# Token pieces in eight stages, loads and ScalarE copies in another order, in a three-block transformer kernel

## The chip, the cores and the metric

The kernel runs on one core of one Trainium2 chip. The metric is the device time of one execution in microseconds, from the runs shown below; lower is better. In this text PE is TensorE (matrix products and transposes), ACT is ScalarE, DVE is VectorE, POOL is GpSimd and SP is SyncE, which issues most of the DMA transfers.

## What is computed

Three blocks, one behind the other, on 4 batches of 768 positions and 512 channels: a chunked attention with 8 memory keys, a mixing block whose features are turned by a learned angle, and a gated block.

```python
# attention: chunks of 32 queries, 16 keys to the left, 8 to the right, 8 memory keys
scores = scale * np.matmul(q_c, k_full.transpose(0, 1, 3, 2))
a = np.exp(scores - np.max(scores, axis=-1, keepdims=True))
a = a / (np.sum(a, axis=-1, keepdims=True) + 1e-09)
out[:, :, c_start:c_end] = np.matmul(a, v_full)
# mixing block
theta = x @ w_theta
zr, zi = x * np.cos(theta), x * np.sin(theta)
y = np.einsum('ts,bsd->btd', w_tok_r, zr) + np.einsum('ts,bsd->btd', w_tok_i, zi)
u = x + y
x = u + np.maximum(u @ w_ch, 0.0)
# gated block
u, v = halves of gelu(x @ w_in)
v_n = (v - mu) / np.sqrt(var + 1e-06) * g_ln
x = x + (u * (np.einsum('ts,bsd->btd', w_sg, v_n) + b_sg)) @ w_out
```

## The kernel before

Every large product is made of three: each operand is split into a rounded part (`_h`, fp32r) and the rest (`_l`), and h·h, h·l and l·h are summed in PSUM. A split is two instructions: one that rounds, and one that subtracts. Weights are split once, in pieces of 128x512 (256 KB): 4 pieces of `w_theta`, 18 of `w_tok` (`GATE - THETAS`), then the others, which the change does not touch.

A batch is 6 tiles of 128 positions (`TILES`), 24 tiles in all. Each tile n goes through these steps. PE makes `scores(n)`; DVE takes the maximum and subtracts it (`find_max`, `shift`, together `soften`); ACT makes `exps(n)` in the single buffer `a_p`; PE turns it over (`transposes`); ACT copies it to `a_pt` (`copy_pt`); PE makes `values(n)`; DVE divides by the sum (`normalise`), which gives the tile x; PE turns x over (`transpose_x`); ACT rounds and copies it (`round_xT`, `copy_xT`), and DVE, or POOL for later tiles, subtracts (`split_xT`). PE then makes `theta(n)`. ACT finds the whole turns in it (`count_turns`, `round_turns`), DVE takes them off (`reduce_theta`, three instructions, of which the second frees the PSUM bank for the next theta), ACT takes the magnitude (`rest_size`) and then sine and cosine (`sine_cosine`), DVE multiplies them by x (`make_z`), ACT rounds (`round_z`) and DVE subtracts (`split_z`). Exponential and sine use different ACT tables, so a change between them is a table load.

The token mixing of a batch has 8 regions R of 128 channels by 384 positions. Each region sums over the 6 tiles of z, with 6 products a tile. In the first batch PE runs regions 0 to 3 side by side, tile by tile, since z comes tile by tile: `mix_first(i)` is 24 products and waits for token pieces up to 3(i+1) and for z(i). The other regions run one by one, and in slots between their tiles PE does the attention steps of the next batch: transposes and scores behind one tile, values, theta and transpose_x behind another. Those of regions 4 to 7, and of regions 8 and 9, are written out by hand (the "dense slots"). In the later batches, and in the gated block, the order is that of a regular loop.

The order of each engine is the order in which its block of the program is written, with semaphores between engines. An engine does its instructions strictly in that order: where one waits, all that is behind it waits too.

At the start SP issues the transfers of `qk` and `v` tiles (two buffers each; `load_qk(n)` waits for scores(n-2), `load_v(n)` for values(n-2)) and of the four theta pieces, and POOL issues the token pieces. A token piece lies in one of four stages, two in `w_stage` and two in `u_stage`; piece m+4 is issued by POOL once piece m is split. `split_token_piece(m)` is POOL's: it rounds the piece (L482) and subtracts (L484), or, where `by_act(m)` says that ACT rounds it (L1176), it waits for ACT and subtracts. The theta pieces are staged in `zf`, rounded by ACT (L1170) and subtracted by DVE (L827).

```python
            pool.wait_ge(qk_loaded[1], 16)
            for m in range(4):
                load_token_piece(m)
            for m in range(GATE - THETAS):
                split_token_piece(m)
                if m + 4 < GATE - THETAS:
                    load_token_piece(m + 4)
```

PSUM bank 4 holds the transposed probabilities, banks 0 and 1 the scores, 2 and 3 the values (and regions 2 and 3 of the first mixing), 5 and 7 theta.

## Time and profile before

| | before |
|---|---|
| median of 3 runs | 746.23 us (745.97 to 748.7) |
| profiled execution | 749.84 us |
| its span, first to last instruction | 748.1 us |
| PE busy | 712.4 us (95% of the span) |
| DVE / ACT / POOL busy | 373.1 / 294.9 / 124.5 us |
| mean granted PE clock | 0.995 |
| read from and written to HBM | 56.95 and 18.87 MB |

The profiled execution is one of its own, some microseconds above the median; durations are taken from it. PE is near its full share from about 60 us on, so what the other engines do counts where PE stands. The profile lists idle time with the engine or transfer that ended it. A granted clock of 1.0 is 2.4 GHz and one of 0.5 is 1.2 GHz.

### The profile page before, as it was taken

How to read it: one execution, taken by the hardware profiler on the slowest of the kernel's cores; microseconds unless marked ns; L12 is line 12 of the kernel's file. 1: busy time of each engine (PE TensorE's matmuls, PEld its weight loads, DVE VectorE, ACT ScalarE, POOL GpSimd, SP SyncE). 2: the span in 40 equal slices, each digit the busy share in tenths (PEclk: the TensorE clock that was granted, in tenths of full speed). 3: DMA queues.
4: the chain of work that ended last, by engine and by line, in shares of the span. 5: the costliest groups of instructions: out<-in, count | busy, mean ns of one | idle time of the engine just before them, and what ended most of it. 6: DMA issues, size and time to landing. Idle time of an engine off the chain costs nothing.

```text
span 748.1 us, 15885 instructions
## 1 busy us (share of the span) xinstructions
PE 712.4 (95%) x6720; PEld 666.9 (89%) x6720; DVE 373.1 (50%) x656; ACT 294.9 (39%) x474; POOL 124.5 (17%) x128
## 2 busy tenths in 40 slices
PE   3888799969999999999999999999999999999998
PEld 2667788858889898999998999989999899998998
DVE  3578546574454645462267345452554615546153
ACT  3467346855565456551244312133121321223210
POOL 2488801101010001101441000010000200002000
PEclk9999999999999999999999999999999999999999
DMA  8795166525540753226444001020010200200002
GB/s 334 245 321 179 35 207 209 190 63 162 179 143 21 252 162 102 64 65 238 151 126 134 9 1 53 32 84 1 1 64 21 84 0 0 74 11 0 0 0 84
DMA packets 38795, 76.69 MB, mean 103 GB/s; under 512 B 3664, under 2 KB 28240, under 8 KB 38224
## 3 DMA queue, kind: packets, MB, share of 16 engines
q1 hardware_dynamic: 35856, 66.40, 26.7%
q0 software_dynamic: 2880, 9.44, 4.1%
q8 instruction: 45, 0.74, 0.4%
q14 instruction: 14, 0.11, 0.0%
HBM read 56.95 MB, written 18.87 MB: 101 GB/s over the span
## 4 chain that ended last, share of the span: by engine, by line
PE 80%; DVE 4%; ACT 2%; issue 2%; ACTq 0%; DVEq 0%
PE ps L733 16%; PE ps L734 16%; PE ps L735 16%; PE ps L613 7%; PE ps L615 7%; PE ps L614 7%; PE ps L601 2%; PE ps L603 2%; PE ps L602 2%; PE ps L575 2%; PE ps L551 1%; DVE z_l L920 1%; PE ps L586 1%; PE ps L561 1%; ACT z_h L1246 1%
## 5 line engine op out<-in xcount | busy, mean ns | idle before, releaser
L613 PE MATMUL ps<-tok_h,z_h 128*128 128x384 f32 x384 | 133.3, 347 | 5.0 <-POOL tok_l L484 4.0
L615 PE MATMUL ps<-tok_h,z_l 128*128 128x384 f32 x384 | 129.5, 337 | 0.0
L614 PE MATMUL ps<-tok_l,z_h 128*128 128x384 f32 x384 | 129.1, 336 | 0.0
L613 PEld LDWEIGHTS ps<-tok_h,z_h 128*128 128x128 f32 x384 | 72.6, 189 | 8.4 <-POOL tok_l L484 4.3
L614 PEld LDWEIGHTS ps<-tok_l,z_h 128*128 128x128 f32 x384 | 72.7, 189 | 0.6
L615 PEld LDWEIGHTS ps<-tok_h,z_l 128*128 128x128 f32 x384 | 72.5, 189 | 0.0
L1118 DVE SCALAR_TENSOR_TENSOR gt<-ps,g_ln,b_sg 128x384 f32<-128x384 f32 x32 | 19.8, 617 | 95.3 <-PE ps L735 95.3
L536 POOL TENSOR_TENSOR rstd<-veps,minus_half 128x1 f32<-128x1 f32 x24 | 17.6, 734 | 288.3 <-DVE veps L1102 288.3
L733 PE MATMUL ps<-sg_h,v_h 128*128 128x384 f32 x192 | 64.1, 334 | 0.0
L734 PE MATMUL ps<-sg_l,v_h 128*128 128x384 f32 x192 | 64.1, 334 | 0.0
L735 PE MATMUL ps<-sg_h,v_l 128*128 128x384 f32 x192 | 64.1, 334 | 0.0
L507 POOL TENSOR_TENSOR xT_l<-xT_f,xT_h 128x512 fp32r<-128x512 f32 x17 | 21.8, 1284 | 202.3 <-ACT xT_f L1205 186.8
L1428 ACT ACTIVATE gd_h<-gt 128x384 fp32r<-128x384 f32 x32 | 16.8, 526 | 88.1 <-DVE gt L1124 88.1
L1392 ACT ACTIVATE x_h<-x_f 128x384 fp32r<-128x384 f32 x32 | 16.8, 524 | 83.0 <-DVE x_f L1065 83.0
L733 PE MATMUL ps<-u_h,ch_h 128*128 128x384 f32 x128 | 43.0, 336 | 0.3 <-DVE u_l L1046 0.2
L735 PE MATMUL ps<-x_h,wi_l 128*128 128x384 f32 x128 | 42.8, 334 | 0.0
L733 PE MATMUL ps<-x_h,wi_h 128*128 128x384 f32 x128 | 42.8, 334 | 0.0
L734 PE MATMUL ps<-x_l,wi_h 128*128 128x384 f32 x128 | 42.8, 334 | 0.0
L735 PE MATMUL ps<-u_h,ch_l 128*128 128x384 f32 x128 | 42.8, 334 | 0.0
L734 PE MATMUL ps<-u_l,ch_h 128*128 128x384 f32 x128 | 42.8, 334 | 0.0
L735 PE MATMUL ps<-gd_h,wo_l 128*128 128x384 f32 x128 | 42.8, 334 | 0.0
L733 PE MATMUL ps<-gd_h,wo_h 128*128 128x384 f32 x128 | 42.8, 334 | 0.0
(121 smaller groups left out, 1577.0 us busy)
## 6 DMA issues: line engine op xcount, KB each, us to landing
a_qk<-in_qk SPq DMA_DIRECT2D x24, 768.0 KB, 5.4
a_v<-in_v SPq DMA_DIRECT2D x24, 520.0 KB, 5.4
u_o<-xT_dram SPq DMA_DIRECT2D x32, 192.0 KB, 3.4
uT_dram<-u_o SPq DMA_DIRECT2D x32, 192.0 KB, 2.6
u_f<-uT_dram SPq DMA_DIRECT2D x4, 1536.0 KB, 6.8
out<-o_s SPq DMA_DIRECT2D x32, 192.0 KB, 1.9
xT_dram<-xT_f SPq DMA_DIRECT2D x18, 256.0 KB, 2.5
w_stage<-in_tok POOLq DMA_DIRECT2D x10, 256.0 KB, 4.6
```

Of the source, the lines that this page charges most:

```text
L507: nc.gpsimd.tensor_tensor(xT_l[:, :, :], xT_f[:, :, :], hi(xT_h[:, :, :]), ALU.subtract)\
L536: nc.gpsimd.tensor_tensor(rstd[:, i % 2, :], veps[:, i % 2, :], minus_half[:, :], ALU.pow)\
L575: last = nc.tensor.matmul(ps[c * CHUNK:(c + 1) * CHUNK, V_BANK + p, pair * VD:(pair + 1) * VD], a_pt[p * HD:(p + 1) * HD, at_q:at_q + CHUN ...
L613: nc.tensor.matmul(o, z_h[:, s, d], tk_h[:, w], start=(s == 0), stop=False)
L614: nc.tensor.matmul(o, z_h[:, s, d], tk_l[:, w], start=False, stop=False)
L615: last = nc.tensor.matmul(o, z_l[:, s, d], tk_h[:, w], start=False, stop=(s == 2 * TILES - 1))
L733: nc.tensor.matmul(o, sh, mh, start=(k == 0), stop=False)
L734: nc.tensor.matmul(o, sh, ml, start=False, stop=False)
L735: last = nc.tensor.matmul(o, sl, mh, start=False, stop=(k == n - 1))
L1118: ins = nc.vector.scalar_tensor_tensor(out=gt[:, r % 2, :], in0=ps[:, r % 4, 0:TH], scalar=g_ln[:, r % FC:r % FC + 1], in1=b_sg[:, half_of ...
L1392: nc.scalar.activation(x2_h[:, r % DC, half_of(r)], x2_f[:, r % DC, half_of(r)], ACT.Copy)\
L1428: nc.scalar.activation(gd_h[:, r % FC, half_of(r)], gt[:, r % 2, :], ACT.Copy)\
```

## The change

It has five parts.

1. SP issues qk, v, qk, v, qk first and the four theta pieces behind them. POOL's first four token pieces now wait for the third qk tile instead of the second.
2. Token pieces 4 to 7 have stages of their own in `zf` (the cosine halves of tiles 0 to 3). So `tok_loaded` is a ring of eight, pieces 4 to 11 are issued two at a time behind the splits of pieces 0 to 3, and later ones behind piece m-4 as before. `rest_size(0)` to `rest_size(3)`, which write into these halves, wait for the splits of pieces 4 to 7.
3. ACT rounds six token pieces (1, 3, 5, 7, 9, 11) instead of three (2, 5, 8); POOL rounds 12 instead of 15.
4. On ACT, copies of `a_pt` stand ahead of theta roundings at the start, and ahead of magnitudes and sines at tiles 5 and 6. On DVE, splits of z stand one make_z later.
5. PE makes theta(6) in the slot of values(7) and not inside the first mixing. In the dense slots, DVE's `reduce_theta` and `normalise` and ACT's `copy_pt` move ahead of z work.

```diff
+    ASIDE = range(4, 8)
 
     def stage_of(n):
         if n < THETAS:
             return zf[:, 2 * TILES - THETAS + n, :]
+        if n - THETAS in ASIDE:
+            return zf[:, 2 * (n - THETAS - 4), :]
         if n >= GATE or (n - THETAS) % 4 < 2:
             return w_stage[:, n % 2, :]
         return u_stage[:, n % 2, :]
 
+    def place_of(m):
+        return (m, 1) if m < 8 else (m % 4, m // 4)
+
     def by_act(m):
-        return m in (2, 5, 8)
+        return m in (1, 3, 5, 7, 9, 11)
...
-        tok_loaded = ring("tok_loaded", 4)
+        tok_loaded = ring("tok_loaded", 8)
...
             load_qk(0)
             load_v(0)
             load_qk(1)
-            load_theta(0)
-            load_theta(1)
             load_v(1)
-            load_theta(2)
-            load_theta(3)
             load_qk(2)
+            for n in range(THETAS):
+                load_theta(n)
...
             def load_token_piece(m):
-                if m >= 4:
-                    pool.wait_ge(tok_split, m - 3)
-                nc.gpsimd.dma_start(stage_of(n), src[:, cols]).then_inc(tok_loaded[m % 4], 16)
+                place, turn = place_of(m)
+                if turn > 1:
+                    pool.wait_ge(tok_split, place + 1 if turn == 2 else m - 3)
+                nc.gpsimd.dma_start(stage_of(n), src[:, cols]).then_inc(tok_loaded[place], 16)
...
-            pool.wait_ge(qk_loaded[1], 16)
+            pool.wait_ge(qk_loaded[0], 32)
             for m in range(4):
                 load_token_piece(m)
             for m in range(GATE - THETAS):
                 split_token_piece(m)
-                if m + 4 < GATE - THETAS:
+                if m < 4:
+                    load_token_piece(2 * m + 4)
+                    load_token_piece(2 * m + 5)
+                elif 8 <= m and m + 4 < GATE - THETAS:
                     load_token_piece(m + 4)
...
-            mix_first(0)
-            theta(TILES)
-            for i in range(1, TILES):
+            for i in range(TILES):
                 mix_first(i)
...
                             values(n)
-                            if n > LAST_X + 1:
-                                theta(n - 1)
+                            theta(n - 1)
                             transpose_x(n)
...
             def rest_size(n):
                 i = n % TILES
                 act.wait_ge(rest_ready, n + 1)
+                if n < len(ASIDE):
+                    act.wait_ge(tok_split, ASIDE[n] + 1)
...
-                round_token_piece(3 * n - 4)
+                if n == 2:
+                    round_token_piece(5)
+                round_token_piece(2 * n + 3)
             n = TILES - 1
             exps(n)
-            rest_size(0)
-            rest_size(1)
             count_turns(n - 2)
             round_xT(n - 1)
             copy_pt(n)
             round_turns(n - 2)
             copy_xT(n - 1)
+            rest_size(0)
+            rest_size(1)
             rest_size(2)
             exps(TILES)
-            sine_cosine(0)
             count_turns(TILES - 2)
             round_xT(TILES - 1)
+            copy_pt(TILES)
             round_turns(TILES - 2)
-            copy_pt(TILES)
+            sine_cosine(0)
             copy_xT(TILES - 1)
...
             round_z(n - 4)
+            count_turns(n - 1)
             round_z(n - 3)
             round_z(n - 2)
-            take_turns(n - 1)
             copy_pt(n)
+            round_turns(n - 1)
+            exps(n + 1)
+            take_xT(n)
             rest_size(n - 1)
             sine_cosine(n - 1)
```

On DVE the new order of the z work and of the dense slots is this (`n` is `TILES + 1` in the middle lines).

```diff
-            for n in range(2, TILES):
+            make_z(2)
+            for n in range(3, TILES):
                 make_z(n)
-                split_z(n)
-            reduce_theta(TILES)
+                split_z(n - 1)
+            split_z(TILES - 1)
             for R in range(4):
                 take_u(R)
...
             make_z(n + 2)
+            reduce_theta(n + 3)
             split_z(TILES)
             split_z(TILES + 1)
-            reduce_theta(n + 3)
+            take_u(7)
+            make_z(n + 3)
             split_z(TILES + 2)
```

The order on ACT at the start of the program: `a_p` is exps, `theta_h` a theta rounding, `a_pt` the copy, `xs_first` and `x_first` the two passes over the transposed x, `tok_h` a token rounding. Before:

```order
L1170 ACTIVATE theta_h<-zf 128x512 x2
L1187 ACTIVATE a_pt<-ps 128x512
L1180 ACTIVATE a_p<-a_p 128x512
L1170 ACTIVATE theta_h<-zf 128x512 x2
L1195 ACTIVATE xs_first<-ps 128x512
L1187 ACTIVATE a_pt<-ps 128x512
L1205 ACTIVATE x_first<-ps 128x512
```

and now:

```order
L1198 ACTIVATE a_pt<-ps 128x512
L1191 ACTIVATE a_p<-a_p 128x512
L1206 ACTIVATE xs_first<-ps 128x512
L1180 ACTIVATE theta_h<-zf 128x512 x2
L1198 ACTIVATE a_pt<-ps 128x512
L1180 ACTIVATE theta_h<-zf 128x512 x2
L1216 ACTIVATE x_first<-ps 128x512
L1187 ACTIVATE tok_h<-w_stage 128x512
L1187 ACTIVATE tok_h<-u_stage 128x512
```

Both first copies of `a_pt` moved ahead of theta roundings (the second one ahead of two of the four), and two token roundings now stand ahead of the third exponential.

The order on DVE in the first mixing: `z_l` is split_z, `zf<-zf,x_first` make_z, the three rows on `ps` and `zf` reduce_theta, `a_max` and `a_p` the softmax of tile 7. Before, from split_z(0) on:

```order
L920 TENSOR_TENSOR z_l<-zf,z_h 128x1024
L911 TENSOR_TENSOR zf<-zf,x_first 128x1024
L925 TENSOR_TENSOR xT_l<-ps,xT_h 128x512
L898 SCALAR_TENSOR_TENSOR ps<-zf,ps 128x512
L901 SCALAR_TENSOR_TENSOR zf<-zf,ps 128x512
L904 TENSOR_SCALAR zf<-zf 128x512
L853 TENSOR_REDUCE a_max<-ps 128x8
L920 TENSOR_TENSOR z_l<-zf,z_h 128x1024
L861 TENSOR_TENSOR a_p<-ps,a_max 128x2x4x64
L911 TENSOR_TENSOR zf<-zf,x_first 128x1024
L920 TENSOR_TENSOR z_l<-zf,z_h 128x1024
L911 TENSOR_TENSOR zf<-zf,x_first 128x1024
L920 TENSOR_TENSOR z_l<-zf,z_h 128x1024
```

and now:

```order
L928 TENSOR_TENSOR z_l<-zf,z_h 128x1024
L906 SCALAR_TENSOR_TENSOR ps<-zf,ps 128x512
L909 SCALAR_TENSOR_TENSOR zf<-zf,ps 128x512
L912 TENSOR_SCALAR zf<-zf 128x512
L919 TENSOR_TENSOR zf<-zf,x_first 128x1024
L933 TENSOR_TENSOR xT_l<-ps,xT_h 128x512
L861 TENSOR_REDUCE a_max<-ps 128x8
L928 TENSOR_TENSOR z_l<-zf,z_h 128x1024
L869 TENSOR_TENSOR a_p<-ps,a_max 128x2x4x64
L919 TENSOR_TENSOR zf<-zf,x_first 128x1024 x2
L928 TENSOR_TENSOR z_l<-zf,z_h 128x1024
L919 TENSOR_TENSOR zf<-zf,x_first 128x1024
L928 TENSOR_TENSOR z_l<-zf,z_h 128x1024
```

reduce_theta(5) and make_z(1) changed places, and from make_z(2) on a make_z stands between a make_z and its split.

The order on DVE at the end of region 7, from make_z(9) on; `u_o` is take_u(7). Before:

```order
L911 TENSOR_TENSOR zf<-zf,a_x 128x1024
L920 TENSOR_TENSOR z_l<-zf,z_h 128x1024 x2
L898 SCALAR_TENSOR_TENSOR ps<-zf,ps 128x512
L901 SCALAR_TENSOR_TENSOR zf<-zf,ps 128x512
L904 TENSOR_SCALAR zf<-zf 128x512
L920 TENSOR_TENSOR z_l<-zf,z_h 128x1024 x2
L911 TENSOR_TENSOR zf<-zf,a_x 128x1024
L920 TENSOR_TENSOR z_l<-zf,z_h 128x1024
L931 TENSOR_TENSOR u_o<-ps,u_o 128x384
```

and now:

```order
L919 TENSOR_TENSOR zf<-zf,a_x 128x1024
L906 SCALAR_TENSOR_TENSOR ps<-zf,ps 128x512
L909 SCALAR_TENSOR_TENSOR zf<-zf,ps 128x512
L912 TENSOR_SCALAR zf<-zf 128x512
L928 TENSOR_TENSOR z_l<-zf,z_h 128x1024 x2
L939 TENSOR_TENSOR u_o<-ps,u_o 128x384
L919 TENSOR_TENSOR zf<-zf,a_x 128x1024
L928 TENSOR_TENSOR z_l<-zf,z_h 128x1024 x3
```

reduce_theta(10) moved ahead of the splits of z(6) and z(7), and take_u(7) and make_z(10) ahead of three splits.

## Rows read from the trace of the kernel before

**Rows 1.** Windows: busy us (instructions) per engine, granted PE clock, DMA share, GB/s.

```profile
23.40:28.70 5.30, 5.30 (x13) 4.03 (x14) 0.54 (x1) 0.63 (x1) 0.28 (x1) 1.00 0.74 247
28.70:54.00 25.30, 22.82 (x595) 18.60 (x594) 19.07 (x37) 17.09 (x31) 18.85 (x18) 1.00 0.84 278
...
63.20:87.20 24.00, 23.96 (x132) 22.98 (x132) 19.42 (x17) 15.63 (x23) 22.51 (x15) 1.00 0.22 63
...
91.20:94.40 3.20, 3.20 (x10) 3.20 (x11) 0.37 (x1) 0.00 (x0) 0.00 (x0) 0.51 0.63 180
...
152.50:157.00 4.50, 4.48 (x13) 3.60 (x14) 0.34 (x1) 4.10 (x6) 0.00 (x0) 0.64 0.01 4
...
178.00:748.00 570.00, 565.84 (x4256) 539.90 (x4255) 269.13 (x500) 195.43 (x327) 52.37 (x59) 1.00 0.22 72
```

**Rows 2.** PE's waits, whole span: line and releaser, us in total, times, longest.

```profile
PE ps L575 <- ACT a_pt L1187: 5.9, 4, 2.7
PE ps L613 <- POOL tok_l L484: 4.0, 1, 4.0
PE ps L586 <- DVE a_x L887: 3.6, 3, 1.9
PE ps L601 <- DVE zf L901: 3.0, 1, 3.0
```

**Rows 3.** Timeline of the start: start us, us, instruction, idle time before it.

```profile
6.49 4.99 SPq L326 DMA_DIRECT2D a_qk<-in_qk  x2
...
12.30 1.19 PE L575 MATMUL ps<-a_v,a_pt 64*32 64x65 f32 x64 [1.20 <-ACT a_pt L1187]
...
18.99 1.17 PE L551 MATMUL ps<-a_qk 64*32 64x64 f32 x63 [1.90 <-DMA a_qk<-in_qk]
...
22.14 1.20 DVE L827 TENSOR_TENSOR theta_l<-zf,theta_h 128x512 fp32r<-128x512 f32 x1
...
23.39 0.79 PE L601 MATMUL ps<-theta_h,xs_first 128*128 128x512 f32 x1 [2.34 <-DVE theta_l L827]
```

**Rows 4.** Timeline from step 6 to the first product of the mixing.

```profile
53.59 1.28 ACT L1233 ACT_TABLE_LOAD   x1
...
57.82 1.21 DVE L911 TENSOR_TENSOR zf<-zf,x_first 128x1024 f32<-128x1024 f32 x1
...
58.33 0.86 PE L575 MATMUL ps<-a_v,a_pt 64*32 64x65 f32 x64 [2.67 <-ACT a_pt L1187]
...
63.20 0.41 PE L613 MATMUL ps<-tok_h,z_h 128*128 128x384 f32 x1 [0.62 <-DVE z_l L920]
```

**Rows 5.** Tile `w_stage` until 95 us: ns min/median/max, starts; last, landing of its transfers.

```profile
L473 POOL DMA_DIRECT2D w_stage<-in_tok x10: 557/596/724, 8.6 to 74.9; - x10
L484 POOL TENSOR_TENSOR tok_l<-w_stage,tok_h x10: 1262/1292/2067, 17.7 to 89.8; 128x512 fp32r<-128x512 f32 x10
L482 POOL TENSOR_SCALAR tok_h<-w_stage x8: 1483/1508/2461, 16.2 to 88.3; 128x512 fp32r<-128x512 f32 x8
L1176 ACT ACTIVATE tok_h<-w_stage x2: 633/638/644, 37.3 to 46.4; 128x512 fp32r<-128x512 f32 x2
...
DMA to landing us min/median/max: 3.0/4.6/8.4
```

**Rows 6.** Timeline: POOL's split of token piece 2.

```profile
32.56 1.28 POOL L484 TENSOR_TENSOR tok_l<-u_stage,tok_h 128x512 fp32r<-128x512 f32 x1 [8.87 <-ACT tok_h L1176]
```

**Rows 7.** Chain of waits in the first mixing: start us, us, what.

```profile
93.76 0.32 PE ps L614
...
94.59 0.17 PE ps L614
```

**Rows 8.** Timeline of VectorE in the first mixing: make_z(4), split_z(4).

```profile
77.92 2.32 DVE L911 TENSOR_TENSOR zf<-zf,x_first 128x1024 f32<-128x1024 f32 x1
81.36 1.23 DVE L920 TENSOR_TENSOR z_l<-zf,z_h 128x1024 fp32r<-128x1024 f32 x1 [1.12 <-ACT z_h L1246]
```

**Rows 9.** Timeline of VectorE ahead of theta(11).

```profile
148.39 2.66 DVE L920 TENSOR_TENSOR z_l<-zf,z_h 128x1024 fp32r<-128x1024 f32 x2 [4.13 <-ACT z_h L1246]
```

More of the change, by code:

```diff
@@ L477, in split_token_piece @@
                 _, _, h, l, cols = PIECES[n]
-                pool.wait_ge(tok_loaded[m % 4], 16 * (m // 4 + 1))
+                place, turn = place_of(m)
+                pool.wait_ge(tok_loaded[place], 16 * turn)
                 if by_act(m):
@@ L934, in _ @@
             soften(0)
-            split_theta_piece(0)
             find_max(1)
@@ L938, in _ @@
             shift(1)
+            split_theta_piece(0)
+            split_xT(0)
             split_theta_piece(1)
+            find_max(2)
             split_theta_piece(2)
-            split_xT(0)
-            find_max(2)
-            normalise(1)
             split_theta_piece(3)
             shift(2)
+            normalise(1)
             split_xT(1)
@@ L952, in _ @@
                 split_xT(n - 1)
+            reduce_theta(TILES - 2)
             make_z(0)
-            reduce_theta(TILES - 2)
             normalise(TILES)
             split_z(0)
+            reduce_theta(TILES - 1)
             make_z(1)
             split_xT(TILES)
-            reduce_theta(TILES - 1)
             find_max(TILES + 1)
@@ L972, in _ @@
             normalise(n)
-            make_z(n - 1)
+            reduce_theta(n - 1)
             soften(n + 2)
@@ L976, in _ @@
             normalise(n + 1)
+            make_z(n - 1)
             reduce_theta(n)
@@ L990, in _ @@
             make_z(n + 2)
+            reduce_theta(n + 3)
             split_z(TILES)
             split_z(TILES + 1)
-            reduce_theta(n + 3)
+            take_u(7)
+            make_z(n + 3)
             split_z(TILES + 2)
             split_z(TILES + 3)
-            make_z(n + 3)
             split_z(TILES + 4)
-            take_u(7)
             n = 2 * TILES
-            reduce_theta(n - 1)
             soften(n + 1)
             normalise(n)
+            reduce_theta(n - 1)
+            soften(n + 2)
             make_z(n - 1)
+            normalise(n + 1)
             split_z(n - 1)
-            soften(n + 2)
-            normalise(n + 1)
             reduce_theta(n)
@@ L1174, in round_token_piece @@
                 _, _, h, _, cols = PIECES[n]
-                act.wait_ge(tok_loaded[m % 4], 16 * (m // 4 + 1))
+                place, turn = place_of(m)
+                act.wait_ge(tok_loaded[place], 16 * turn)
                 nc.scalar.activation(h[:, cols], stage_of(n), ACT.Copy).then_inc(tok_hi_act, 1)
@@ L1253, in _ @@
             exps(0)
+            copy_pt(0)
+            exps(1)
+            round_xT(0)
             round_theta_piece(0)
             round_theta_piece(1)
-            copy_pt(0)
-            exps(1)
+            copy_pt(1)
             round_theta_piece(2)
             round_theta_piece(3)
-            round_xT(0)
-            copy_pt(1)
             copy_xT(0)
+            round_token_piece(1)
+            round_token_piece(3)
             act.wait_ge(consts_ready, 4)
@@ L1290, in _ @@
             round_z(0)
-            count_turns(TILES - 1)
+            take_turns(TILES - 1)
             round_xT(TILES)
-            round_turns(TILES - 1)
             rest_size(3)
@@ L1300, in _ @@
             round_z(2)
-            count_turns(TILES)
             rest_size(5)
@@ L1304, in _ @@
             round_z(3)
-            round_turns(TILES)
             sine_cosine(5)
@@ L1312, in _ @@
             copy_pt(n)
-            rest_size(n - 1)
-            sine_cosine(n - 1)
             exps(n + 1)
+            take_turns(n - 1)
             take_xT(n)
-            copy_pt(n + 1)
-            exps(n + 2)
-            take_turns(n)
-            take_xT(n + 1)
-            for n in range(TILES + 3, 2 * TILES):
+            for n in range(TILES + 2, 2 * TILES):
                 copy_pt(n)
@@ L1333, in _ @@
             round_z(n - 4)
+            count_turns(n - 1)
             round_z(n - 3)
             round_z(n - 2)
-            take_turns(n - 1)
             copy_pt(n)
+            round_turns(n - 1)
+            exps(n + 1)
+            take_xT(n)
             rest_size(n - 1)
             sine_cosine(n - 1)
-            exps(n + 1)
-            take_xT(n)
+            copy_pt(n + 1)
             round_z(n - 1)
-            for R in range(REGIONS + 1, NR - REGIONS):
+            exps(n + 2)
+            take_turns(n)
+            take_xT(n + 1)
+            rest_size(n)
+            sine_cosine(n)
+            for R in range(REGIONS + 2, NR - REGIONS):
                 b, r = R // REGIONS, R % REGIONS
```

## The prediction

> **What bounds the kernel now.** I read the kernel first by windows cut at the changes of stage, then by TensorE's waits, then by the timeline at each of those waits. From 178 us to the end TensorE is busy 565.84 of 570 us [rows 1]: nothing before that point is worth more there than the time by which it ends earlier, and no edit shortens that work. So the change can win only idle time and half-rate time ahead of 178 us. The reader is to see four losses there: the start (until the first `theta` at 23.39 us), the softmax steps (25.3 us with 22.82 busy), the wait of 4.0 for the last token piece at the head of tile 5 of the first mixing, and one of 3.0 ahead of `theta(11)` [rows 1 to 3]. After each of the last two the granted clock reads about half: 0.51 for 3.2 us, 0.64 for 4.5 us [rows 1], so each wait costs more than its length. I call "step n" TensorE's transposes(n), scores(n+1), values(n), theta(n-1) and transpose_x(n).
>
> **Part 1, the start.** Before, the third `qk` tile is issued at 6.49 us behind four theta pieces and beside four token pieces that GpSimd issues, and scores(2) waits 1.90 us for it until 18.99; values(0) waits 1.20 us for a copy of `a_pt` that stood behind two theta roundings on ScalarE [rows 3]. After, SyncE has qk, v, qk, v, qk and then the theta pieces, GpSimd's first token pieces wait for that third qk tile, and both softmax copies stand ahead of theta roundings. Both waits go: 1.9 + 1.2 = 3.1, and scores(2) starts at 15.9. From its start to the first `theta` it was 4.4 us before (18.99 to 23.39). I keep the 4.4: behind the first two theta roundings now come copy_pt(1), then the other two (0.64 each, as a token piece of the same size [rows 5]), and VectorE's four splits, of which the last took 1.20 us with GpSimd at work [rows 3]. So theta(0) starts at 20.3: **-3.1**. What is late next is VectorE's fourth split. Bounds: -1.2 if qk(2) comes no sooner (issued at 6.49, in at 18.99: 12.5 us to land [rows 3]), -1.4 if the theta pieces, now last in line, land 1.7 us too late, -3.6 if GpSimd does not stretch the last split. The 12 products of theta(0) filled the 5.3 us window to 28.70, against 24.0 - 120 x 0.175 = 3.0 for theta(6) inside the window to 87.20 [rows 1, 7]; I leave them at the slow rate, since TensorE stands as much before them, and -2.3 more is the other end.
> The row shows qk(2) landing last of a crowd that two queues issued. The Trainium skill (DMA: Bandwidth & Descriptors, Queues, rings and completion order) says an engine serves the queues that have work in turn, a packet each; by it the four token pieces on the other queue delayed qk(2), and by it holding them back gives the full 1.9.
>
> **Part 2, steps 1 to 5.** The window has 25.3 - 22.8 = 2.5 us of idle. Of the four waits for `a_pt`, 5.9 together, 1.20 is values(0), 2.67 values(6), and 2.0 are left [rows 2 to 4]: 1.1 at values(4), whose copy stood behind two magnitudes (rest_size) on ScalarE, and 0.8 at step 12 (part 5). The 1.1 goes (the magnitudes now follow the copy), and of the other 1.4, issue waits that may come back, I take 1.0: **-2.1**. Against it: ScalarE rounds six token pieces and not three, 0.64 each [rows 5]. Three more are 1.9 us of ScalarE in a stage where it is busy 17.09 of 25.3 us, so they hide, if the piece is there. Whoever waits behind is exps(n+1), and TensorE behind that. Pieces land 3.0 to 8.4 us after their issue (median 4.6), and GpSimd spends 1.5 on a rounding, 1.3 on a split and 0.6 on an issue [rows 5]: with piece 0 in at 20, pieces 6 and 7 are issued near 26.6 and land at 30 to 31, ScalarE comes to piece 7 near 29.4, and exps(3) is needed at 32. That is 1 us of slack, the same at pieces 9 and 11. Bounds: -2.5, and +3 if the slack is missed by 2 us in two steps.
> The four aside stages lie in tiles 0 to 3 of `zf`, so rest_size(0) to (3) now wait for splits 5 to 8. Pieces 4 to 7 are split near 34 to 40 by the same arithmetic; rest_size(0) comes at 45. Nothing, while that lead of 5 us or more lasts.
>
> **Part 3, step 6 to the first mixing.** Before: a table load at 53.59 and two sines ahead of the copy, so values(6) waits 2.67 us, and the first product comes at 63.20, after 0.62 more for `z_l` [rows 4]. Let T be the end of theta(4) (54.0 before). After: copy at T+1.7, load of 1.28 until T+3.6, sines until T+4.85, make_z(0) 1.2 until T+6.1 (reduce_theta(4) is done before it), normalise(6) until T+7.2, round_z(0) behind the second pair of sines until T+7.6, split_z(0) 1.23 until T+8.9. TensorE's 2.67 us wait therefore turns into two, for x(6) and for z(0): 8.9 against 9.2, **-0.3**. Bounds -2 and +1.
>
> **Part 4, the first mixing (six tiles of 24 products).** A product takes 0.17 to 0.18 in the chain, 0.32 at the low clock, so a tile is 4.2 us [rows 7]. GpSimd is what ends it: its last split is over at 91.1, and TensorE stands 4.0 us for it and then runs 10 products in 3.2 us, where 10 x 0.17 would do: 1.5 [rows 1, 2, 7]. After, three GpSimd roundings of 1.5 less, no 8.9 us of standing for ScalarE's rounding of piece 2 [rows 6], and eight pieces in flight: 18 pieces at 2.8 plus 0.6 us per issue, less 6 x 1.5, from 20 us, end at 72 to 78. The 18th is needed at 57 + 5 x 4.2 = 78 or later. Gone: -4.0 - 1.5. What comes last next is the z chain. Before it was serial: make_z 2.32, 1.1 of waiting for round_z, split 1.23, together 4.6 us a tile [rows 8]. Now a make_z stands between a round_z and its split: 2.32 + 1.23 = 3.6, under 4.2. But z(1) comes late once: behind take_turns(5) (which waits for round_z(0)), reduce_theta(5), make_z(1), split_xT(6) and find_max(7), at T+14.5 to T+15.5, where TensorE is ready at T+13.2; and z(2) another 0 to 2.2 late. I take 1.8 + 1.1 = +2.9: **-2.6**. theta(6) itself (3.0) only moves. Bounds -4.2 and -1.0, and +1.5 more if the clock falls.
> The row shows make_z at 2.32 us with GpSimd at work and 1.21 where it is not hit [rows 4, 8]. The Trainium skill (SBUF — State Buffer, Who interferes with whom) makes that an exclusive lock: with two SBUF inputs VectorE stands until GpSimd's instruction ends. By it each make_z next to GpSimd costs up to one GpSimd instruction, and once GpSimd is through, near 75, only 1.2.
>
> **Part 5, the dense slots.** (a) theta(6) now stands between values(7) and transpose_x(7), over normalise(7): one wait for `a_x` goes, 1.2 of the 3.6 in the view. (b) reduce_theta(10) stood behind two z splits of 2.66 us on VectorE, which waited for ScalarE; it now goes ahead of them. theta(11) waited 3.0 for it, and then took 4.5 instead of 3.0: -3.0 - 1.5 [rows 1, 2, 9]. Next behind it is z(8) for region 8, at about T' + 5.5 against a need at T' + 7.5 (T' the end of region 7). (c) At step 12, 0.8 for `a_pt` and 1.9 for `a_x` came from round_z and reduce_theta(11) ahead of them [rows 2]; now the copy and normalise(12) come first, and 0.3 is left: -2.5. Sum **-8.2**; bounds -9.5 and -4.5.
>
> **Sum.** -3.1 - 2.1 - 0.3 - 2.6 - 8.2 = -16.3. The profiled execution has a span of 748.1 and a time of 749.84; less 16.3 it is 733.5. The median of the runs is 746.23, 3.6 under it: 746.23 - 16.3 = **729.9**.
>
> **Rivals.**
> A, ScalarE's token roundings hold the exponentials. For it: the slack of 1 us, and DMA busy 0.84 of the softmax window already [rows 1]. Against: between 24 and 27 us little is in flight after the start has drained. If two to three steps lose 3 us each, +6 to +9, and 1 to 2 for a lower clock: 737 to 741. Chance 0.16.
> B, the z chain and the clock. The two waits before the first mixing and the one at z(1) come close together; the clock fell after 4.0 and after 3.0 us of standing. If it falls, +1.5, and with every make_z at 2.32 another +2 to +3: 733 to 735. Chance 0.16.
> C, slower than before. Token pieces land 4 us late in each of the steps 2 to 5: TensorE stands 4.0 at every exps and restarts at half clock (1.5), 4 x 5.5 = 22, the 2.1 of part 2 lost too: 729.9 + 24.1 = 754. It decides from the point where pieces take over 9 us to land in mid-stage; the longest of the `w_stage` pieces is 8.4 [rows 5], in the crowded start. Chance 0.03.
> D, the change does less than it says: qk(2) comes no sooner and the theta pieces later, part 1 is -1.2, the z waits at their upper bounds, the slots at -4.5: 746.2 - 6 = 740. Chance 0.06.
> Forecast as worked out, 725 to 733: 0.59.
>
> **How the numbers follow.** Range 723 to 740: the forecast, a faster theta(0) (2.3) at its lower end, B, most of A and D. Outside stay C, the far end of A and what would be under 723 (0.16 together). A measurement here can tell about 0.5%, 3.7 us, from no change: faster means under 742.5. Only C and the worst of A are not: faster 0.93, same 0.04, slower 0.03.
>
> **What would show it.** The first theta product at 20 to 21 us; no wait for `a_qk` after the first; token splits over before 78; no TensorE wait for `tok_l`; new ones for `x` and `z_l` of 1 to 2 us near 55 to 65; theta(11) right behind region 7 at a clock of 1.0; steps from 178 on unchanged. A wait for `a_p` in steps 2 to 5 would be A, a clock near 0.5 in the first mixing B.

## The result and the profile after

The changed kernel takes **739.03 us** (median of 4 runs, 738.81 to 739.43) beside 747.47 for the kernel before on the same chip (4 runs, 745.97 to 749.06): a ratio of 0.9883 [0.9855, 0.9911], 8.4 us less. 16.3 less was forecast, twice what came; the forecast of 729.9 also stood on a median of before that was 1.2 lower. The profiled execution has a span of 737.4 us (before 748.1; a second profile of the kernel before, taken later, 746.0). Since spans differ between executions, both are in the ledger. Each term is a difference of times on TensorE; theta(6), 3.0 us, is counted with the slots, as in the prediction.

| part | before | before, again | after | forecast | measured against one / the other |
|---|---|---|---|---|---|
| 1: start of theta(0) | 23.4 | 21.3 | 19.7 | -3.1 | -3.7 / -1.6 |
| 2: from there to the end of theta(4) | 30.6 | 29.9 | 34.6 | **-2.1** | **+4.0 / +4.7** |
| 3: on to the first mixing | 9.2 | 9.7 | 8.8 | -0.3 | -0.4 / -0.9 |
| 4: first mixing (before, with theta(6)) | 33.8 | 33.8 | 28.9 | -2.6 | -1.9 / -1.9 |
| 5: on to the end of theta(12) | 80.6 | 80.7 | 74.8 | -8.2 | -8.8 / -8.9 |
| sum | | | | -16.3 | -10.7 / -8.6 |

The windows of after, cut as in [rows 1] (us, busy us and instructions of PE, PEld, DVE, ACT and POOL, granted clock, DMA share, GB/s): theta(0); steps 1 to 5; from there to the first mixing; the mixing; the slots with theta(12); the rest.

```profile
19.70:25.10 5.40, 5.38 (x13) 4.16 (x14) 1.54 (x4) 1.78 (x3) 5.31 (x6) 0.50 1.02 371
25.10:54.40 29.30, 24.32 (x595) 19.71 (x594) 18.48 (x37) 17.62 (x32) 27.43 (x27) 0.93 0.81 268
54.40:63.20 8.80, 6.19 (x153) 4.68 (x151) 7.95 (x12) 8.74 (x14) 7.97 (x7) 1.00 1.01 364
63.20:92.10 28.90, 27.25 (x146) 26.70 (x147) 19.20 (x19) 13.96 (x20) 10.49 (x7) 0.94 0.19 63
...
92.10:166.90 74.80, 74.57 (x1231) 64.85 (x1231) 47.95 (x72) 54.90 (x74) 8.76 (x8) 1.00 0.58 188
167.00:737.00 570.00, 566.17 (x4258) 540.14 (x4256) 269.37 (x500) 195.70 (x327) 52.47 (x59) 1.00 0.22 72
```

The last row is the last of [rows 1]: 566 busy of 570 us, unchanged. The slots are now almost without idle time (74.57 of 74.80). Steps 1 to 5 have 2.5 us more of idle time than before (5.0 against 2.5) and 1.5 us more of busy time (24.32 against 22.82, with the same number of products), at a granted clock of 0.93. TensorE's waits show which idle time this is, beside [rows 2]:

```profile
PE ps L562 <- DMA a_qk<-in_qk: 5.1, 1, 5.1
PE ps L586 <- issue: 4.7, 2, 3.2
PE ps L572 <- ACT a_p L1191: 3.0, 2, 2.4
PE ps L624 <- DVE z_l L928: 2.5, 2, 1.7
PE ps L597 <- DVE a_x L895: 2.2, 2, 1.8
PE ps L562 <- issue: 1.6, 1, 1.6
```

The four waits for `a_pt`, the 4.0 for `tok_l` and the 3.0 for `zf` of [rows 2] are gone, and `a_qk` is waited for only once, by scores(0). New is a wait of 4.7 us in two pieces in `values` (L586) with nothing that releases it: "issue". It is the largest loss after the first transfer, and here it is in the timeline of TensorE, with the 1.6 of the last row above, which is of the same kind and cuts scores(2) behind its 17th product (then values(2) and values(3), scores(4) between):

```profile
16.78 0.94 PE L562 MATMUL ps<-a_qk 64*32 64x64 f32 x46 [1.58 <-issue]
...
27.07 0.81 PE L586 MATMUL ps<-a_v,a_pt 64*32 64x65 f32 x59
29.41 0.31 PE L586 MATMUL ps<-a_v,a_pt 64*32 64x65 f32 x5 [1.54 <-issue]
...
33.49 0.86 PE L562 MATMUL ps<-a_qk 64*32 64x64 f32 x64
34.44 0.63 PE L586 MATMUL ps<-a_v,a_pt 64*32 64x65 f32 x37
38.23 0.45 PE L586 MATMUL ps<-a_v,a_pt 64*32 64x65 f32 x27 [3.16 <-issue]
```

A group of 64 small products is cut in the middle, where all of its data is there. The kernel before has such a cut of 1.0 us at the same 37th product of values(3). Around the longer one, in windows with their granted clock:

```profile
34.00:36.00 2.00, 0.97 (x68) 0.67 (x60) 1.22 (x2) 2.00 (x4) 2.00 (x2) 1.00 1.15 399
36.00:38.30 2.30, 0.07 (x9) 0.07 (x14) 0.00 (x0) 0.08 (x1) 2.22 (x3) 1.00 0.85 336
38.30:43.00 4.70, 4.70 (x39) 3.66 (x39) 3.38 (x7) 0.63 (x1) 4.62 (x4) 0.64 0.66 194
```

From 36.0 to 38.3 TensorE, VectorE and ScalarE all stand. After it theta(2) takes 4.6 us instead of 3.0 and the clock reads 0.64 over a window that begins at 1.2 GHz: 1.6 us more. What TensorE waits for stands in the table of DMA queues. Between 35.5 and 37.5 us (packets, MB, share of the 16 engines' time):

```profile
q1 hardware_dynamic: 150, 0.49, 68.6%
q0 software_dynamic: 83, 0.25, 32.5%
q8 instruction: 1, 0.02, 3.0%
```

A queue of the kind "instruction" brings one packet (16.4 KB; 45 packets and 0.74 MB in the whole span). It starts at 35.8 and keeps its engine 0.96 us (3.0% of 16 x 2 us), and TensorE goes on at 38.23, 2.4 later. In the kernel before the packet starts at 35.7 and TensorE goes on at 38.05, 2.4 later too. So the theory that the experiments start from: **TensorE's instructions come in blocks by DMA**; where it runs through a block faster than the next one arrives, it stands. Two things are then open: whether the *place* of the block's end in the stream of instructions makes the wait, or the *load* on the DMA engines, which carry the token pieces.

The traces of all kernels of this document bear the theory out in two ways. They have 48 such issue waits of TensorE ahead of the first mixing. In 45 of them TensorE goes on 2.2 to 2.6 us after the start of an instruction packet; in the other three it is 3.1 to 3.4, and there the packet itself took 1.7 to 2.1 us instead of about 1. And the waits stand at few places: behind the 221st, 475th, 601st, 728th, 854th, 981st or 1107th product in TensorE's records, to within one, that is, 126 or 127 apart or twice that, whatever the products are and whatever was put in ahead of them.

### The profile page after: what moved, and what is told of

It reads as the page before. It is cut to its first block, busy times and chain, and to the rows that moved or that the text cites. A ratio compares the mean times of both kernels' runs of the same rounds, so it can differ in the third digit from the quotient of the medians.

```text
span 737.4 us, 15894 instructions
## 1 busy us (share of the span) xinstructions
PE 711.7 (97%) x6720; PEld 666.5 (90%) x6720; DVE 372.2 (50%) x656; ACT 299.4 (41%) x479; POOL 116.0 (16%) x125
## 4 chain that ended last, share of the span: by engine, by line
PE 89%; DVE 4%; ACT 3%; issue 3%; DMA 1%; DVEq 0%; ACTq 0%
PE ps L741 16%; PE ps L742 16%; PE ps L743 16%; PE ps L624 8%; PE ps L626 8%; PE ps L625 8%; PE ps L612 4%; PE ps L614 3%; PE ps L613 3%; PE ps L586 2%; PE ps L562 2%; PE ps L572 1%; PE ps L597 1%; DVE z_l L928 1%; DVE zf L919 1%
```

## Experiments

Ratios are to the kernel before on the same chip with a 95% interval; "after" is the changed kernel. "Issue waits" are TensorE's in scores, values and theta of steps 1 to 6. Experiments 1 to 4, 5 to 8, 9 to 12 and 13 to 16 share a chip each; the medians of the kernel before on these chips differ by up to 0.7 us. Waits are read in one profiled execution of each kernel.

**1. One token piece a split instead of two.** Less is in flight in the steps.

```diff
-                if m < 4:
-                    load_token_piece(2 * m + 4)
-                    load_token_piece(2 * m + 5)
-                elif 8 <= m and m + 4 < GATE - THETAS:
+                if m + 4 < GATE - THETAS:
```

> The changed kernel, but GpSimd issues one token piece (m+4) behind each split m, as the kernel before did, instead of two behind each of the first four; stages, roundings and all orders stay. Between 28 and 38 us one or two pieces fewer are in flight. Theory F (TensorE's 'issue' waits in values(2) and values(3), 1.54 and 3.16 us, are its instructions arriving by DMA behind data transfers): the two together fall from 4.7 us to 1 to 3 us, the half-rate time behind the second goes, and the kernel is 2 to 4 us faster than the changed one (735 to 737 where that has 739.0). Rival G (the waits belong to the place in TensorE's instruction stream and the pace at which it is used, whatever else moves): they stay within 0.5 us of 1.5 and 3.2, and the time stays at 739. Rival H (single issue starves the splits): token splits end later than 74 us and TensorE waits for tok_l, slower by 1 to 4 us.

Measured: 742.02, 0.9918 [0.9899, 0.9938], 3 us slower than the change and not 2 to 4 faster. Its waits:

```profile
PE ps L569 <- ACT a_p L1188: 8.6, 2, 6.1
...
PE ps L583 <- issue: 1.3, 1, 1.3
```

Of the 4.7 us in `values` 1.3 are left, yet exps(3) now stands behind a token rounding whose piece is late, and TensorE 6.1 us behind that: rival A's mechanism, which the second piece a split keeps away. Since TensorE itself was held there, just ahead of values(3), the smaller issue wait says little on the load.

**2. The same number of transfers, four of them thin.**

```diff
+                if 8 <= m < 12:
+                    thin = slice(cols.start, cols.start + 32)
+                    nc.gpsimd.dma_start(stage_of(n)[:, 0:32], src[:, thin]).then_inc(tok_loaded[place], 16)
```

> The changed kernel, but token pieces 8 to 11 are loaded only 32 columns wide out of 512 (the rest of the stage keeps what an earlier piece left), so about 1 MB of transfers leaves the stretch from 29 to 38 us and no instruction of any engine moves. It leaves part of the token weights out. Theory F: the issue wait of 3.16 us in values(3) falls to under 1.5 us, the half rate behind it (theta(2) took 4.6 instead of 3.0 us) goes, and the kernel is 3 to 5 us faster than the changed one. Rival G: the wait stays at 3.2 us and the time within 1 us of 739.

Measured: 737.83, 0.9863 [0.984, 0.9887], some 1 us faster where 3 to 5 were expected; it leaves out most of four token pieces. Issue waits 0.30 and 2.63 in `values`, theta(2) still at half clock. Pieces 8 to 11 are not what makes most of the wait: from 30 to 36 us the DMA engines stay about 0.9 busy without them.

**3. VectorE's order at the end of region 7 put back** (part 5b alone undone).

```diff
-            reduce_theta(n + 3)
             split_z(TILES)
             split_z(TILES + 1)
+            reduce_theta(n + 3)
```

> The changed kernel with one edit of part 5 undone: reduce_theta(10) stands behind the splits of z(6) and z(7) on VectorE again. By the prediction's part 5(b) theta(11) waits some 3 us for it again and then runs at the low clock for 1.5 us: 4.5 us slower than the changed kernel, 743.5. Rival: the splits no longer wait for ScalarE there, or z(8) was what came last all the time, and the difference is under 1.5 us.

Measured: 743.64, 0.9944 [0.9926, 0.9963], 4.6 over after's median. The wait is back:

```profile
PE ps L612 <- DVE zf L909: 2.9, 1, 2.9
```

In the profiled execution (745.05) theta(11) then takes 2.3 us longer than in the changed kernel, at the low clock. That is 5.2 there, and 4.6 by medians: the mechanism of part 5b, and its 4.5, are confirmed.

**4. The first transfers in the old order** (part 1's loads undone).

```diff
             load_qk(1)
+            load_theta(0)
+            load_theta(1)
             load_v(1)
+            load_theta(2)
+            load_theta(3)
             load_qk(2)
-            for n in range(THETAS):
-                load_theta(n)
...
-            pool.wait_ge(qk_loaded[0], 32)
+            pool.wait_ge(qk_loaded[1], 16)
```

> The changed kernel with part 1's transfers undone: SyncE issues the theta pieces between the first qk and v tiles again and GpSimd's token pieces wait for the second qk tile only; the orders on ScalarE and VectorE stay new. By the prediction's part 1: scores(2) waits about 1.9 us for qk(2) again, the first theta product comes at 21.5 to 23 us instead of 19.7, so 2 to 3 us slower than the changed kernel (741 to 742). Theory F adds that token pieces then come 3 us sooner, so that transfers and instruction arrivals meet elsewhere: the issue waits in values(2) and values(3) change by more than 0.5 us. Rival G: they stay at 1.5 and 3.2 us.

Measured: 736.56, 0.9854 [0.9832, 0.9876], no slower than after, where 2 to 3 us were expected. theta(0) starts at 23.03 (after 19.72), since scores(2) waits 2.44 for its tile. But theta(5) starts at 57.5 against 56.9: 3.3 us ahead at the start is 0.6 at the end of the steps. Its issue waits in `values`:

```profile
PE ps L588 <- issue: 2.6, 1, 2.6
```

One instead of two, and theta(2) loses 1.1 us to the low clock instead of 1.6. So most of what part 1 wins at the start is given back as time in which TensorE waits for instructions, or runs slower behind that.

**5 and 6. Place against load.** Both leave ScalarE two token roundings, so that pieces can come late without holding an exponential (`return m in (1, 3)`). 5 also issues pieces 4 to 11 only behind values(3); 6 leaves the issues as they are.

```diff
-                if m < 4:
-                    load_token_piece(2 * m + 4)
-                    load_token_piece(2 * m + 5)
+                if m == 3:
+                    pool.wait_ge(pv_ready, 4)
+                    for k in range(4, 12):
+                        load_token_piece(k)
```

> The changed kernel, with ScalarE rounding only token pieces 1 and 3, and GpSimd issuing pieces 4 to 11 only once values(3) is over, so that none of their transfers is in flight from 24 to 38 us. It is compared with the next kernel, which differs in the hold alone. Theory F (data transfers delay the arrival of TensorE's instructions): the issue waits in values(2) and values(3) fall to 0 to 0.5 and 0.5 to 1.2 us, against 0.3 to 1.5 and 2.6 to 3.4. Rival G (place in the instruction stream alone): unchanged at about 1 and 3 us. Splits then end late, near 90 us, so the total is 3 to 8 us slower than the changed kernel by both.

> The changed kernel, with ScalarE rounding token pieces 1 and 3 only and GpSimd the other sixteen; loads as in the changed kernel. Four GpSimd roundings of 1.5 more: splits end near 80 instead of 74 us. By the prediction's part 4 TensorE needs the last at 79 to 80, so the time stays within 1.5 us of the changed kernel's 739. Rival: exps(3) and exps(4) no longer stand behind token roundings and steps 2 to 4 get faster by 1 us or more.

Measured: 743.35, 0.9942 [0.9922, 0.9962] and 738.54, 0.9887 [0.9866, 0.9908]. The issue waits in `values`, of 5 and then of 6:

```profile
PE ps L587 <- issue: 2.4, 2, 1.3
```

```profile
PE ps L586 <- issue: 4.1, 2, 3.7
```

In values(3) that is 1.27 with no token piece under way and 3.73 with them: there the load adds 2.5, and 1.3 stands without it. At the other places it is the other way round: values(2) waits 1.15 in 5, where at most 0.5 was expected, and 0.39 in 6, and scores(6) waits 1.45 in 5 while 6 has 0.48 in scores(7). All together from theta(0) on it is 3.9 and 4.6. So the load matters at the one place where the wait is longest; that it matters in general is not shown. The first mixing begins at 59.8 in 5 and at 62.3 in 6. 5 is slower all the same since `tok_l` is waited for again (4.95) in the mixing.

**7 and 8. The place moved by small products.** If a block ends at a fixed number of instructions, products put in ahead of it move the wait. In theta(0), in its third group, 48 or 24 products of `ident` with itself into a free bank:

```diff
+                    if n == 0 and c == 2:
+                        for _ in range(48):
+                            nc.tensor.matmul(ps[0:CHUNK, H_BANK, 0:KEYS], ident[0:HD, 0:CHUNK], ident[0:HD, 0:KEYS],
+                                             start=True, stop=True)
```

> The changed kernel with 48 small products of the identity (64x32 by 64x64, into a PSUM bank that is free) put into the middle of theta(0). They compute nothing that is used; they move every later place in TensorE's instruction stream by 48 products, at a cost of 0.7 to 1.0 us there. If the waits in values(2) at product 59 and in values(3) at product 37 are arrivals of a block of some 127 products that is asked for about 100 products ahead (theory G, the place), they move to values(2) at product 11 and scores(4) at product 53, where 3 us of theta products lie between asking and needing: both fall to under 1 us, the half rate of theta(2) goes, and the kernel is 3 to 5 us faster than the changed one (734 to 736). Theory F alone (transfers, wherever the place is): the waits stay at 1.5 and 3 us in sum 4 to 5, at other instructions, and the kernel is 0.5 to 1 us slower.

> The same with 24 small products. By theory G the first place moves to values(2) at product 35, with no theta product between asking and needing, so its wait stays (1 to 2.5 us); the second moves to values(3) at product 13, with some 8 theta products between, so its wait falls from 3.2 to 0 to 1.5 us: 1 to 3 us faster than the changed kernel. Theory F alone: waits of 4 to 5 us in sum, as in the changed kernel, 0.5 us slower.

Measured: 746.4 (739.57 to 749.88), 0.9964 [0.9936, 0.9993] and 739.66 (735.48 to 743.84), 0.9911 [0.9876, 0.9946]. The products cost more than the 0.7 to 1.0 us expected: each has two records in the trace, and issued to one place of the array they took 0.11 us a record in 7, where TensorE ran at half rate all through theta(0), and 0.06 in 8, 10.3 us for 48 and 2.9 for 24. For 7 that is more than all it loses. The waits moved: in 8 (24 products, 48 more records) there is none in values(2) or values(3), and one of 2.4 behind the 51st product of values(6) (the expectation of 10 calls that place values(5)); in 7 there are three, 1.1 in theta(2), 2.2 in values(4) and 2.2 in values(5). Neither kernel is faster than the change, and the runs of 8 spread from 735.5 to 743.8, its profile being of the fastest.

**9 and 10. The same, cheap.** 16 or 24 products, each at another place of the array.

```diff
+                    if n == 0 and c == 2:
+                        for k in range(16):
+                            at_c, at_p = k % 8 // 2, k % 2
+                            nc.tensor.matmul(ps[at_c * CHUNK:(at_c + 1) * CHUNK, T_BANK + at_p, 0:KEYS], ...
```

> The changed kernel with 16 small products of the identity in the middle of theta(0), spread over the quarters of the array as the score products are, so that they cost about 0.5 us at half rate there. Such a product has two records in the trace: later places move by 32 records. Theory G (a block of some 127 records of TensorE's stream is asked for about 100 ahead): the places move from values(2) at 59 and values(3) at 37 to 27 and 5; the first keeps 0.5 to 1.5 us of wait, the second has none, and the one of the sixth block falls inside theta(5), where none is seen. So 3 us faster than the changed kernel, 735.5 to 737. If what the pads in the run before brought came by chance (its runs spread from 735.5 to 743.8), this one lies at 739.

> The same with 24 cheap products, 48 records, the shift of the run before without its 2.9 us of cost in theta(0). Theory G: no issue wait in values(2) and values(3), as there, one of about 2.4 us in values(5) at record 51 again, all theta products of steps 2 to 5 at the high clock; 2 to 4 us faster than the changed kernel, 735 to 737. Theory F alone (load, not place): as the changed kernel, 739 to 740.

Measured: 736.65, 0.9871 [0.9845, 0.9897] and 737.27, 0.9883 [0.9862, 0.9905]. TensorE's timeline of 10, values(2), values(3) and values(6):

```profile
27.12 0.86 PE L586 MATMUL ps<-a_v,a_pt 64*32 64x65 f32 x64
...
32.71 0.86 PE L586 MATMUL ps<-a_v,a_pt 64*32 64x65 f32 x64
...
51.39 0.74 PE L586 MATMUL ps<-a_v,a_pt 64*32 64x65 f32 x51
54.36 0.34 PE L586 MATMUL ps<-a_v,a_pt 64*32 64x65 f32 x13 [2.22 <-issue]
```

values(2) and values(3) run whole, and thetas 1 to 3 take 3.0 each. With more work put in, the issue waits from theta(0) on fall from 4.5 to 4.7 us in the changed kernel to 1.7 in 9 and 3.5 in 10, and the first mixing begins at 58.9 and 59.4 instead of 63.2: where a block ends decides how long TensorE stands. It is not that TensorE was later there: values(2) begins at 27.1 in 10 and in the changed kernel, as the clock rises about 1.5 us sooner in theta(0) of 10, which pays for the added products. But a block ends every 127 records or so (64 for a scores or a values group, 12 for theta). The next ends then fall into theta(4) and values(6) in 10 (1.3 and 2.2, with theta(5) at the low clock behind the second) and into scores(5) and theta(5) in 9 (0.5 and 1.2), and the z chain is what comes late (3.49 for `z_l` in 10). By medians 2.4 and 1.8 us of gain over the change are left, but by their ratios (0.9871 and 0.9883, beside 0.9883) a gain in time is not shown for either.

**11. Experiment 10 with the first transfers in the old order**, as in 4.

> The same 24 cheap products together with the old order of the first transfers. If those transfers matter only through where the issue waits fall, then without these waits the new order is worth its 3.3 us of an earlier theta(0), and this kernel is 2 to 4 us slower than the one before it. If the time is set from the z chain on, whose start depends on ScalarE and VectorE and not on theta(0), the two are within 1 us.

Measured: 739.13, 0.9892 [0.9871, 0.9913], 1.9 over 10 by medians. The two intervals overlap for the most part. In the traces theta(0) starts 2.5 us later than in 10, the first mixing 1.9 later, and it ends 2.5 later, with the same issue waits (1.1 and 2.0). So with the two waits out of the way the start that the new transfers win is passed on, which in 4 it was not; its worth in time, about 1.9, is not clear of the noise.

**12. Part 5 alone**, on the kernel before: theta(6) in step 7, and DVE's and ACT's order of the slots as changed.

```diff
-            mix_first(0)
-            theta(TILES)
-            for i in range(1, TILES):
+            for i in range(TILES):
                 mix_first(i)
...
```

> The kernel before with part 5 of the change alone: theta(6) in the slot of values(7), and the orders of VectorE and ScalarE from there to theta(12). By the prediction: -8.2, of which the 3.0 of theta(6), that leave the first mixing, are not seen, since tile 5 still waits for the last token split at 91 us; so 5.2 us faster than the kernel before, 742.8 where that has 748.0. Rival: without theta(6) ahead of it TensorE waits longer for tokens and z and runs longer at half clock, and 3 us or less are left.

Measured: 740.58, 0.9912 [0.989, 0.9933]: -6.7 against the shared median of before, 747.26. The wait for `tok_l` (4.0) is still there, those for `zf` and the two longer ones for `a_x` are gone.

**13 and 14. Both kernels again**, with a second profile of each.

> The kernel before, once more, with a profile of its own. In the run of part 5 alone, whose start is the same program, scores(2) began at 17.1 us without a wait for qk(2) and theta(0) at 21.0, where the profile of before had a wait of 1.90 and 23.4. Theory S (that wait comes and goes from one execution to the next): theta(0) at 21 to 22 us here and a span of 743 to 746. Rival: part 5's kernel moved code or transfers, and this one shows 1.9 us and 23.4 again, with a span of 748.

> The changed kernel, once more, on the chip of the two below. Waits in values(2) 0.3 to 1.6 and in values(3) 2.6 to 3.7 us, 0.987 to 0.990 of the kernel before.

Measured: 747.27, 0.999 [0.9969, 1.0011] and 739.56, 0.9881 [0.9854, 0.9908]. The steps of before, again, and its issue wait in `values`:

```profile
25.90:51.20 25.30, 22.11 (x594) 18.07 (x593) 20.54 (x37) 17.18 (x31) 19.24 (x18) 1.00 0.87 286
```

```profile
PE ps L575 <- issue: 2.0, 1, 2.0
```

In this execution scores(2) waits 0.2 us for its tile, not the 1.9 of [rows 3], and in 12, which starts like before, not at all. The changed kernel's issue waits are 0.45 and 3.71 this time, 4.2 together, with theta(2) at 5.1 us. A fourth one, 0.3, is in scores(6).

**15. The fastest that follows from it**: two roundings for ScalarE (6) and 16 cheap products (9).

> ScalarE rounds token pieces 1 and 3 only, and 16 small products stand in the middle of theta(0): the two edits that alone gave 738.5 and 736.7. Additive: no long issue wait in steps 2 and 3, z(1) about 1 us sooner than in the changed kernel, 735 to 736.5, the fastest of all so far. Rival: GpSimd's last split then comes too late, since TensorE arrives 3 us sooner at the mixing, and waits for tok_l: 738 or more.

Measured: **734.85** (733.59 to 737.88, 6 runs), 0.9837 [0.9806, 0.9868], 4.7 us under the changed kernel of 14 on the same chip (ratio 0.9881 [0.9854, 0.9908]; the ends of the two intervals overlap). Its longest waits behind the first transfer:

```profile
PE ps L630 <- DVE z_l L934: 2.4, 1, 2.4
PE ps L618 <- issue: 1.9, 1, 1.9
```

The first mixing begins at 57.6 instead of 63.2.

**16. The change without part 5**: parts 1 to 4 alone.

> The changed kernel without part 5: theta(6) back inside the first mixing and the old order from there to theta(12), so parts 1 to 4 alone. If the parts add up, it is what part 5 leaves of the change: 8.4 - 6.7 = 1.7 us faster than the kernel before, 745.5. By the prediction's sum parts 1 to 4 alone were worth 8.1 plus the 3.0 of theta(6) that part 5 counts against them: 11 us, 736. Theta(6) in the mixing also covers the wait for z(1) of 1.7 us, so up to 2 us more than additive: 743.5 to 745.5.

Measured: 745.92 (740.61 to 748.85, 12 runs), 0.9977 [0.9954, 1.0], -1.8. With 12 it makes 8.5, and the whole change 8.4: within the noise the halves add up, and four fifths of the gain is the slots'. By the prediction's sum parts 1 to 4 alone were worth 11 us. Its runs spread over 8 us; why is open.

## Which step of the prediction failed, and which held

**What bounds the kernel** held: nothing behind theta(12) changed, and all of the gain is idle time and half-rate time ahead of it.

**Part 2 is the step that failed**: "of the other 1.4, issue waits that may come back, I take 1.0". The rest of it held. No exponential waits for a rounding in steps 2 to 5, the 1.1 for `a_pt` is gone (it stood ahead of values(5), where the prediction says values(4)), and rest_size(0) to (3) wait for nothing. But the issue waits were no residue that can go away. They are blocks of instructions on their way: 1.0 us in `values` before, 4.7 after, plus 1.6 of half clock behind the longer one, and -1.1 for `a_pt`. This makes +4.2 where -2.1 was written, and the bound of +3 stood on another cause. 8 to 10 move the waits by moving the place, 5 and 6 show what the token transfers add in values(3) (1.3 without, 3.7 with them), and 4 shows the waits take back what the start wins. The profile had the row that should have warned: an issue wait in the middle of a group of equal products, with all data there, in a window with DMA at 0.84 [rows 1], into which the change then puts more transfers.

**Part 1** came out at 19.7 (forecast 20.3), and part of that agreement is luck. scores(2) starts at 14.85 and not at 15.9, but from there to theta(0) it is 4.9 and not 4.4, with an issue wait of 1.6 in it that the sum does not have. Its term was also too large: 1.9 of the 3.1 was a wait of that one execution, 0.2 in the next. Against the second profile it is -1.6 [rows 3]. The rule of the Trainium skill on queues (DMA: Bandwidth & Descriptors, Queues, rings and completion order) was borne out only in part: with the token pieces held back qk(2) is no longer waited for, and with the old transfers in 4 and 11 it is, by 2.4 and 2.6 us, but in the kernel before that wait was 1.9 in one execution and 0.2 in the other, and 12 has none. theta(0) stayed at half rate, as taken.

**Part 3** held: 8.8 of 8.9 forecast, and the one wait became two (1.8 for `a_x`, then `z_l`).

**Part 4** held as to what goes, and its sum missed by 0.7. GpSimd's last split starts here:

```profile
72.67 1.28 POOL L492 TENSOR_TENSOR tok_l<-w_stage,tok_h 128x512 fp32r<-128x512 f32 x1
```

It is over at 73.95 (72 to 78 forecast), 17 us earlier, and TensorE never waits for it. The wait for the z chain came one tile later than forecast: 1.8 was forecast for z(1) and 0 to 2.2 for z(2). The split of z(1) is over at 69.0, when TensorE ends the first tile, which the low clock made 1.5 longer, so nothing shows there. TensorE waits at the first product of the third tile, for z(2):

```profile
75.18 0.41 PE L624 MATMUL ps<-tok_h,z_h 128*128 128x384 f32 x1 [1.65 <-DVE z_l L928]
```

The half of rival B that came is the clock:

```profile
63.10:66.60 3.50, 3.42 (x11) 3.46 (x12) 3.40 (x5) 2.54 (x6) 3.42 (x3) 0.51 0.33 111
```

Eleven products in 3.4 us where 11 x 0.17 would do: 1.5. On VectorE, z work next to GpSimd takes 2.33 and later 1.21:

```profile
72.70 2.33 DVE L928 TENSOR_TENSOR z_l<-zf,z_h 128x1024 fp32r<-128x1024 f32 x1
74.95 1.21 DVE L919 TENSOR_TENSOR zf<-zf,x_first 128x1024 f32<-128x1024 f32 x1
```

From the end of GpSimd's last split on, each one takes 1.21. With the lock that the Trainium skill describes (SBUF — State Buffer, Who interferes with whom) this trace agrees.

**Part 5** held: -8.8 measured, -8.2 forecast; 3 shows the largest piece of it (4.6 for 4.5), and 12 gives -6.7 by medians when nothing else is changed (5.2 was expected there, as the 3.0 of theta(6) does not show while the last token split still holds the mixing).

**Of the rivals**, A did not come, though 1 shows that it is real where fewer pieces are under way; B came by half; D's time, 740, is the one measured, but not its reason: it put the loss at the start, the z waits and the slots. **Left open**: what makes TensorE ask for a block at the time it does, and which transfers delay it by how much; no record of the trace shows when a block is asked for. The granted clock fell in the same place in several runs and not in all, and what decides that was not tried.

## What to carry over

A wait put down to "issue" in the middle of a group of equal instructions is not slack: look for an instruction packet in the DMA queues, and count it as a resource that many small instructions in a row use up, the more so, as 5 and 6 suggest, beside a crowded DMA. Before work is moved forward, ask what is limited behind it by something other than data; here 3.3 us won at the start were 0.6 at the end of the stage. A wait for a transfer in the first 20 us should be read in two executions before it becomes a term of a sum.

## What was not expected of the hardware

- Blocks of instructions of 16.4 KB arrive over the DMA engines and cost TensorE up to 3.7 us of standing at a time (14), where the DMA engines had no time to spare (share 1.04 from 33 to 38 us). The Trainium skill (Runtime: NRT & Kernel Launch, Instruction fetch mechanics) has each engine fetch 16 KiB blocks over a DMA queue of its own, hidden behind issue. The size agrees with these packets; that it is hidden does not hold in this trace, where small products go by at 0.013 us each.
- Moving where a block ends, by adding 16 products that compute nothing, made the kernel faster (15 against 6: 734.85 and 738.54, ratios 0.9837 and 0.9887 with intervals that just meet). In its trace the long wait of 3.7 us is gone, and the added products took 0.5 us.
- Small products issued to one place of the array took 0.06 to 0.11 us a record (8 and 7), and spread over eight places 0.02 to 0.03 (15, 10 and 9).
- Theta(0) ran at half rate in both kernels, 5.3 and 5.4 us for its 12 products, but the granted clock reads 1.00 in [rows 1] and 0.50 after. In the trace of the kernel before the first entry of the clock is at 29.5 us, so the 1.00 ahead of it is not a measured level.
